# Value product with 32-column weights, and other sites for attention and routing

## The chip, the cores and the metric

One core of a Trainium2 chip runs the whole program. The metric is the device time of one execution in microseconds (us), as the median of several runs. The engines are TensorE (PE in the profile, with its weight loads on a line of their own, PEld), VectorE (DVE), ScalarE (ACT), GpSimd (POOL) and SyncE (SP, which here only issues DMAs). Each engine takes its instructions in order, and the engines wait for each other through semaphores.

## The reference

Three stages follow one another over 3072 tokens of 512 numbers. The first is attention in chunks of 32 queries: each chunk sees 8 memory keys and a window of 16 + 32 + 8 keys around itself, 64 keys in all, for 8 heads of size 64 and 4 batches of 768 tokens. The second is a dense layer with `h * cos(h)`. The third routes each token to at most one of 8 experts.

```python
for c in range(nc):                                   # attention, chunks of 32
    scores = scale * (q_c @ k_full.T)                 # k_full: 8 memory keys + the window
    a = exp(scores - max); a = a / (sum(a) + 1e-9)
    out[c] = a @ v_full                               # the value product
h = x @ w_in; g = h * cos(h); x = g @ w_out           # 512 -> 2048 -> 512
compute = x @ w_skip > 0                              # routing
e = argmax(x @ w_gate); gate = softmax(x @ w_gate)[e]
out = x + where(compute, gate * (relu(x @ w1[e]) @ w2[e]), 0)
```

## The kernel before

The 3072 tokens are 24 tiles of 128. Three tiles make a block, so there are 8 blocks. All products of the dense layer run in three passes on split numbers (a high part, a low part): 12 matmuls of 384 columns for one of the 16 slices of `h` (`up`, line 686), and 9 matmuls of 512 columns for its way back (`down`, line 700).

In block B, f runs over the 16 slices. TensorE does `up(f)`, then site 2f, then `down(f-2)`, then site 2f+1. A site is a place at which a step of the attention of the next block or of the routing of the block before is put in. Lists at the top of the file (`ATTENTION`, `ROUTER`) say which step goes to which of the 32 sites, and all engines walk the same lists, each doing its part. Steps at one site go in alphabetical order.

Between `up(f)` and `down(f)` the slice goes back and forth: ACT copies `h` twice out of PSUM (`take_h`, lines 866 and 867), DVE takes off whole turns (`fraction`, lines 1094 and 1096), ACT takes the sine (`cosine`, line 890), DVE multiplies (`g_of`, line 1089), ACT makes the high part (`g_high`, line 876) and DVE the low part (`g_low`, line 1100), for which `down(f)` waits. ACT does per f: `take_h(f)`, site 2f, `g_high(f-1)`, `cosine(f)`, site 2f+1. DVE does per f: `g_of(f-1)`, site 2f, `fraction(f)`, `g_low(f-1)`, site 2f+1. In block 0 ACT and DVE also split the weights, one part per f after site 2f+1: ACT makes a high part (lines 826 and 830), then DVE the low part (lines 977 and 983). In f = 1 of the next block ACT copies the finished result of a block out of PSUM after `cosine(1)` (`take_y`, line 898, three tiles); `down` of the new block may write there only after that.

The steps of attention for one tile are `scores` (PE 606: 32 matmuls in the code and 64 in the trace, with weights of 64 rows by 32 columns and 64 moving columns; DVE 1001 and 1006: maximum and difference, into `probs`), `exp` (ACT 839, which needs another function table than the sine, so that two table loads go with it), `sum` (DVE 1013 to 1019: sum, reciprocal, scaling), `probs` (PE 621: 4 transposes into a bank of PSUM; ACT 843 copies them to `probsT`), `values` (PE 642: again 32 in the code and 64 in the trace, with weights of 64 by 64 and 32 moving columns, in pairs on two corners of the array) and `x` (ACT 849 and DVE 1023: high and low part of the layer's input). The steps of routing are `x1` (PE 654: 4 transposes of a finished tile; DVE 1037 copies), `logits` (PE 664: small matmuls of 9 columns; DVE 1040 copies), `route`, `rexp` and `gate` (DVE, ACT, DVE).

`probs`, `x1` and `logits` share one PSUM bank, `turn`. Each of them on TensorE waits until the use before it has been copied out (`t_free`).

The prologue does the attention of block 0 by a list of its own (`PROLOGUE`), with the steps `w_in`, which split the first weights. The loads of tiles 0 to 2, of `w_in` and of `w_out` are issued by SP in one row at the start. `up(0)` of block 0 waits for the last `x` of the prologue. In the prologue `scores` of a tile writes `s_ps`, so it waits until DVE has read the scores of the tile before (`s_free`).

Of the kernel before, what the change touches and what calls it, by code (L numbers as in the profile page):

```python
# [29 lines left out]
P = 128  # L30
# [7 lines left out]


ATTENTION = []  # L40
for _j, _b in enumerate((0, 10, 20)):
    ATTENTION += [(_b + 1, "scores", _j), (_b + 2, "exp", _j), (_b + 3, "sum", _j), (_b + 5, "probs", _j),
                  (_b + 7, "values", _j), (_b + 8, "x", _j)]
ROUTER = [(4, "x1", 0), (5, "logits", 0), (7, "x1", 1), (8, "logits", 1), (24, "x1", 2),
          (25, "logits", 2), (26, "route", 0), (27, "rexp", 0), (28, "gate", 0)]


PROLOGUE = [("scores", 0), ("scores", 1), ("exp", 0), ("sum", 0), ("exp", 1), ("probs", 0), ("values", 0),
            ("sum", 1), ("x", 0), ("scores", 2), ("exp", 2), ("probs", 1), ("values", 1), ("w_in", 0), ("sum", 2),
            ("x", 1), ("probs", 2), ("values", 2), ("w_in", 1), ("x", 2), ("w_in", 2)]  # L50
SPLIT_FIRST = 3
T_STEPS = ("probs", "x1", "logits")

# [16 lines left out]
def program(nc, qk, v, w_in, w_out, w_skip, w_gate, w1, w2, out, x_mid):  # L70
# [25 lines left out]
    with ctx:  # L96
# [201 lines left out]
        def wait(eng, s, n):  # L298

            if not isinstance(n, int) or n > 0:  # L300
                eng.wait_ge(s, n)
# [27 lines left out]
        def is_first(B):  # L329
            return isinstance(B, int) and B == -1  # L330

        def probs_bank(B):
            return h_ps[:, 0, :] if is_first(B) else turn[:, 0, :]

        def x_bank(B, j):
            return y_ps[:, j, :] if is_first(B) else s_ps[:, 0, :]
# [67 lines left out]
        def _(sp):  # L404
            def load_qk(tile, to_q, to_k, ld):
                sp.dma_start(to_q, qk[bass.ds(tile, 1), :, 0:HP * P].rearrange("a p n -> (a p) n")).then_inc(ld, 16)
                sp.dma_start(to_k, qk[bass.ds(tile, 1), :, HP * P:].rearrange("a p n -> (a p) n")).then_inc(ld, 16)
# [19 lines left out]
                sp.dma_start(out[rows, :], x1[:, j, :]).then_inc(x1_st[j], 16)  # L427

            load_qk(0, flat(q_sb), flat(k_sb), qk_ld)
            load_v(0, flat(v_sb), v_ld)  # L430
            load_qk(1, flat(q_pre[:, 0]), flat(k_pre[:, 0]), pre_qk_ld[0])
            load_v(1, flat(v_pre[:, 0]), pre_v_ld[0])
            load_in(0)
            load_qk(2, flat(q_pre[:, 1]), flat(k_pre[:, 1]), pre_qk_ld[1])
            load_v(2, flat(v_pre[:, 1]), pre_v_ld[1])
            for n in range(1, 4):
                load_in(n)
# [145 lines left out]
        def _(pe):  # L583
# [3 lines left out]
            def attend(B, half, step, j):  # L587
                T = tile_of(B, j)
                ahead = is_first(B) and j > 0
                if step == "scores":  # L590
                    if ahead:
                        pe.wait_ge(pre_qk_ld[j - 1], 32)
                    else:
                        pe.wait_ge(qk_ld, 32 * loads_of(B, j))

                    wait(pe, s_free, T)
                    if not is_first(B):
                        pe.wait_ge(x_free, T)
                    carry(pe)
                    queries = q_pre[:, j - 1, :, :] if ahead else q_sb[:, :, :]  # L600
                    windows = k_pre[:, j - 1, :, :, :] if ahead else k_sb[:, :, :, :]
                    for hp in range(HP):
                        for par in range(2):
                            rows = slice(par * WIN, (par + 1) * WIN)
                            for c in range(CPT):
                                last = pe.matmul(  # L606
                                    s_ps[c * CHUNK:(c + 1) * CHUNK, par, hp * WIN:(hp + 1) * WIN],
                                    queries[rows, hp, c * CHUNK:(c + 1) * CHUNK],
                                    windows[rows, hp, c, :],
                                    start=True, stop=True)  # L610
                    last.then_inc(s_full, 1)
                elif step == "probs":
                    if is_first(B):
                        wait(pe, first_free, j)
                    else:
                        turn_is_free(B, step, j)

                    pe.wait_ge(norm_done, T + 1)
                    to = probs_bank(B)
                    for hp in range(HP):  # L620
                        last = pe.transpose(to[:, hp * P:(hp + 1) * P],  # L621
                                            probs[:, par_of(half, j), hp, :, :].rearrange("p a k -> p (a k)"), ident[:, :])
                    last.then_inc(first_full if is_first(B) else t_full, 1)
                elif step == "values":

                    wait_probs_taken(pe, B, j)
                    if ahead:
                        pe.wait_ge(pre_v_ld[j - 1], 16)
                    else:
                        pe.wait_ge(v_ld, 16 * loads_of(B, j))  # L630

                    if not is_first(B):
                        pe.wait_ge(s_free, T + 1)
                    carry(pe)
                    to = x_bank(B, j)
                    windows = v_pre[:, j - 1, :, :] if ahead else v_sb[:, :, :]
                    for hp in range(HP):
                        for c in range(CPT):
                            for par in range(2):
                                rows = slice(par * WIN, (par + 1) * WIN)  # L640
                                first = hp * P + c * CHUNK
                                last = pe.matmul(  # L642
                                    to[par * HD:(par + 1) * HD, first:first + CHUNK],
                                    windows[rows, c, hp * HD:(hp + 1) * HD],
                                    probsT[rows, hp, c * CHUNK:(c + 1) * CHUNK], start=True, stop=True)
                    last.then_inc(v_full, 1)

# [324 lines left out]
        def _(dve):  # L972
# [12 lines left out]
            def attend(B, half, step, j):  # L985
                T = tile_of(B, j)
                t = (BT + j) if half == 0 else j
                if step == "scores":
                    dve.wait_ge(s_full, T + 1)
                    sc = s_ps[:, :, 0:HP * WIN].rearrange("p a (h k) -> p a h k", k=WIN)  # L990

                    if t == 0:
                        e = s_ps[0:CHUNK, :, 0:HP * WIN].rearrange("p a (h k) -> p a h k", k=WIN)
                        dve.memset(e[:, :, :, NMEM:NMEM + LEFT], MASKED).then_inc(masked, 1)
                    if t == TPB - 1:
                        e = s_ps[P - CHUNK:P, :, 0:HP * WIN].rearrange("p a (h k) -> p a h k", k=WIN)
                        dve.memset(e[:, :, :, WIN - RIGHT:WIN], MASKED).then_inc(masked, 1)
                    if t in (0, TPB - 1):

                        dve.wait_ge(masked, mask_count(B, half, t))  # L1000
                    dve.tensor_reduce(row_max[:, :, :], sc, AX.X, ALU.max).then_inc(max_done, 1)
                    dve.wait_ge(max_done, T + 1)
                    if not (isinstance(T, int) and T < 2):
# [295 lines left out]
```

## Time and profile before

| | us |
|---|---|
| median of 3 runs | 922.83 |
| lowest, highest | 921.09, 925.05 |
| the profiled execution | 920.39 |
| its span, first to last instruction | 918.7 |
| PE busy | 841.1 (92%) |
| PE weight loads busy | 745.2 (81%) |
| DVE busy | 525.8 (57%) |
| ACT busy | 468.6 (51%) |

Stretches of the trace, in us from the start of the span: the prologue ends at 33.99, when `up(0)` of block 0 starts; block 0 goes on to 112.9, when `up(0)` of block 1 starts; blocks 1 to 6, which have both attention and routing, and block 7, which has routing alone, end at 693.8 with the last `take_y`; the sort of the tokens and the experts follow. A profiled line gives the start, the length, the engine, the line of the kernel, the tiles and how many instructions are merged in it; the length runs to the end of the last of them. Matmuls overlap, so one that lasts 0.33 us can be followed by the next after 0.17 us.

### The profile page before, as it was taken

The page shows a single profiled execution, that of the slowest core. Times are in us where ns is not written, and L with a number is a line of the kernel's source. Part 1 is how long each engine was busy: PE and PEld are TensorE (multiplying, and loading weights), DVE is VectorE, ACT ScalarE, POOL GpSimd, SP SyncE. Part 2 cuts the span into 40 slices and gives each one's busy share as a digit, 9 for nine tenths or more (in the row PEclk, how much of TensorE's full clock was granted, in tenths as well). Part 3 has the DMA queues.
Part 4 walks back from the last instruction along what each step waited for, and adds up shares of the span by engine and source line. Part 5 has one row for each costly group of instructions (what it writes and reads, how often), then busy time and mean ns, then how long its engine had stood idle before and what let it go on. Part 6 is the DMA issues. An engine that isn't in the chain of part 4 may idle for free.

```text
span 918.7 us, 20139 instructions
## 1 busy us (share of the span) xinstructions
PE 841.1 (92%) x7922; PEld 745.2 (81%) x7923; DVE 525.8 (57%) x1030; ACT 468.6 (51%) x809; POOL 49.4 (5%) x57
## 2 busy tenths in 40 slices
PE   4799999999999999999999999999994688999995
PEld 3788878887987887788878878888983587999994
DVE  3577655545556455455545564554457576666664
ACT  2566655555556455555555564554443255444442
POOL 0000000000000000000000000000011211111110
PEclk9999999999999999999999999999997799999998
DMA  9811131112113110311121122002016355665653
GB/s 345 286 59 41 42 106 57 59 59 93 59 59 100 63 59 26 104 59 59 56 95 59 56 96 69 24 1 70 1 36 217 115 215 212 227 214 217 221 195 113
DMA packets 40685, 97.38 MB, mean 106 GB/s; under 512 B 5852, under 2 KB 5852, under 8 KB 40608
## 3 DMA queue, kind: packets, MB, share of 16 engines
q1 hardware_dynamic: 37632, 90.21, 28.6%
q0 software_dynamic: 2976, 6.05, 1.8%
q8 instruction: 60, 0.98, 0.5%
q14 instruction: 17, 0.14, 0.0%
HBM read 82.34 MB, written 16.79 MB: 108 GB/s over the span
## 4 chain that ended last, share of the span: by engine, by line
PE 77%; DVE 7%; ACT 7%; issue 4%; DMA 3%; POOL 1%; SPq 0%; ACTq 0%; POOLq 0%; DVEq 0%
PE h_ps L686 26%; PE y_ps L700 24%; PE h_ps L787 8%; PE y_ps L802 7%; PE s_ps L642 5%; ACT L839 2%; DMA xg<-x_mid,idx_from 2%; PE s_ps L606 2%; PE turn L621 1%; ACT L890 1%; PE turn L654 1%; ACT us L867 1%; PE y_ps L642 1%; DMA k_pre<-qk 1%; PE turn L664 1%
## 5 line engine op out<-in xcount | busy, mean ns | idle before, releaser
L686 PE MATMUL h_ps<-xT_hi,in_hi 128*128 128x384 f32 x512 | 179.2, 350 | 2.6 <-DVE xT_lo L1023 1.4
L686 PE MATMUL h_ps<-xT_hi,in_lo 128*128 128x384 f32 x512 | 172.8, 337 | 0.0
L686 PE MATMUL h_ps<-xT_lo,in_hi 128*128 128x384 f32 x512 | 172.4, 337 | 0.0
L866 ACT ACTIVATE hs<-h_ps 128x384 f32<-128x384 f32 x128 | 62.7, 490 | 199.8 <-PE h_ps L686 199.8
L700 PE MATMUL y_ps<-out_hi,g_hi 128*128 128x512 f32 x384 | 151.9, 396 | 4.8 <-DVE g_lo L1100 4.8
L700 PE MATMUL y_ps<-out_hi,g_lo 128*128 128x512 f32 x384 | 151.8, 395 | 0.0
L700 PE MATMUL y_ps<-out_lo,g_hi 128*128 128x512 f32 x384 | 151.3, 394 | 0.0
L1094 DVE TENSOR_SCALAR whole<-us 128x384 f32<-128x384 f32 x128 | 47.2, 368 | 124.2 <-ACT us L867 124.2
L686 PEld LDWEIGHTS h_ps<-xT_hi,in_hi 128*128 128x128 f32 x512 | 96.7, 189 | 8.3 <-issue 1.6
L890 ACT ACTIVATE us<-us 128x384 f32<-128x384 f32 x128 | 67.2, 525 | 68.8 <-DVE us L1096 68.5
L686 PEld LDWEIGHTS h_ps<-xT_lo,in_hi 128*128 128x128 f32 x512 | 96.8, 189 | 2.5
L686 PEld LDWEIGHTS h_ps<-xT_hi,in_lo 128*128 128x128 f32 x512 | 96.5, 188 | 0.0
L1100 DVE TENSOR_TENSOR g_lo<-hs,g_hi 128x384 fp32r<-128x384 f32 x128 | 70.8, 553 | 28.7 <-ACT g_hi L876 28.7
L700 PEld LDWEIGHTS y_ps<-out_hi,g_hi 128*128 128x128 f32 x384 | 72.1, 188 | 18.1 <-DVE g_lo L1100 6.2
L700 PEld LDWEIGHTS y_ps<-out_hi,g_lo 128*128 128x128 f32 x384 | 72.0, 188 | 15.6
L700 PEld LDWEIGHTS y_ps<-out_lo,g_hi 128*128 128x128 f32 x384 | 72.1, 188 | 11.9
L787 PE MATMUL h_ps<-xgT_hi,w_hi 128*128 128x256 f32 x256 | 73.6, 287 | 3.8 <-DVE xgT_lo L1228 1.4
L1089 DVE TENSOR_TENSOR hs<-hs,us 128x384 f32<-128x384 f32 x128 | 71.0, 554 | 8.6 <-ACT us L890 2.2
L1096 DVE TENSOR_TENSOR us<-us,whole 128x384 f32<-128x384 f32 x128 | 71.5, 559 | 4.4
L876 ACT ACTIVATE g_hi<-hs 128x384 fp32r<-128x384 f32 x128 | 67.3, 526 | 12.7 <-DVE hs L1089 12.7
L787 PE MATMUL h_ps<-xgT_lo,w_hi 128*128 128x256 f32 x256 | 73.0, 285 | 0.0
L787 PE MATMUL h_ps<-xgT_hi,w_lo 128*128 128x256 f32 x256 | 72.9, 285 | 0.0
(147 smaller groups left out, 1243.7 us busy)
## 6 DMA issues: line engine op xcount, KB each, us to landing
raw<-w SPq DMA_DIRECT2D x72, 512.0 KB, 5.4
k_sb<-qk SPq DMA_DIRECT2D x22, 512.0 KB, 4.6
v_sb<-v SPq DMA_DIRECT2D x22, 512.0 KB, 3.5
x_mid<-x SPq DMA_DIRECT2D x24, 256.0 KB, 3.7
out<-x SPq DMA_DIRECT2D x24, 256.0 KB, 3.7
q_sb<-qk SPq DMA_DIRECT2D x22, 256.0 KB, 2.7
in_raw<-w_in SPq DMA_DIRECT2D x4, 1024.0 KB, 14.7
out_raw<-w_out SPq DMA_DIRECT2D x4, 1024.0 KB, 15.2
```

Source lines behind the costliest of these rows:

```text
L642: last = pe.matmul(to[par * HD:(par + 1) * HD, first:first + CHUNK], windows[rows, c, hp * HD:(hp + 1) * HD], probsT[rows, hp, c * CHUNK:( ...
L686: last = pe.matmul(h_ps[:, f % 2, 0:BN], w[:, dc, f * P:(f + 1) * P], x[:, half, dc, :], start=(n == 0), stop=(n == 3 * DC - 1))
L700: last = pe.matmul(y_ps[:, j, :], g[:, f % RING, j * P:(j + 1) * P], w[:, f, :], start=(f == 0 and n == 0), stop=(f == FT - 1 and n == 2))
L787: last = pe.matmul(h_ps[:, g % 2, (f % 2) * SLOT:(f % 2 + 1) * SLOT], w[:, dc, f * P:(f + 1) * P], x[:, dc, :], start=(n == 0), stop=(n == ...
L802: last = pe.matmul(y_ps[:, a, :], g[:, f, a * P:(a + 1) * P], w[:, f, :], start=(f == 0 and n == 0), stop=(f == EFT - 1 and n == 2))
L866: act.activation(hs[:, f % 2, :], h_ps[:, f % 2, 0:BN], ACT.Copy)
L876: act.activation(g_hi[:, f % RING, :], hs[:, f % 2, :], ACT.Copy).then_inc(ghi_done, 1)
L890: act.activation(us[:, f % 2, :], us[:, f % 2, :], ACT.Sin, scale=TWO_PI).then_inc(cos_done, 1)
L1089: dve.tensor_tensor(hs[:, f % 2, :], hs[:, f % 2, :], us[:, f % 2, :], ALU.mult).then_inc(g_done, 1)
L1094: dve.tensor_scalar(whole[:, :], us[:, f % 2, :], ROUND, ROUND, ALU.add, ALU.subtract).then_inc(whole_done, 1)
L1096: dve.tensor_tensor(us[:, f % 2, :], us[:, f % 2, :], whole[:, :], ALU.subtract).then_inc(frac_done, 1)
L1100: dve.tensor_tensor(g_lo[:, f % RING, :], hs[:, f % 2, :], g_hi[:, f % RING, :].bitcast(F32), ALU.subtract).then_inc(glo_done, 1)
```

## The change

It does four things. The value product of each tile is cut into 64 matmuls of the code (128 as the trace counts) with weights of 64 by 32, four in a row on four different pieces of the array (two column groups for each half of the rows), where it had 32 (64) with weights of 64 by 64; what is computed stays the same. Attention and routing in the blocks move to other sites; `x` shares its site with `values`, and no two uses of `turn` are now nearer than two sites. In the prologue the scores of tile 1 go to `h_ps`, and `scores` of tile 2 comes before `values` of tile 0, with other moves in the list; the transposed probabilities go to `turn`. The first loads come in the order q and k of tile 0, q and k of tile 1, v of 0, q and k of 2, v of 1, `w_in` 0, v of 2.

```diff
-for _j, _b in enumerate((0, 10, 20)):
-    ATTENTION += [(_b + 1, "scores", _j), (_b + 2, "exp", _j), (_b + 3, "sum", _j), (_b + 5, "probs", _j),
-                  (_b + 7, "values", _j), (_b + 8, "x", _j)]
-ROUTER = [(4, "x1", 0), (5, "logits", 0), (7, "x1", 1), (8, "logits", 1), (24, "x1", 2),
-          (25, "logits", 2), (26, "route", 0), (27, "rexp", 0), (28, "gate", 0)]
-
-
-PROLOGUE = [("scores", 0), ("scores", 1), ("exp", 0), ("sum", 0), ("exp", 1), ("probs", 0), ("values", 0),
-            ("sum", 1), ("x", 0), ("scores", 2), ("exp", 2), ("probs", 1), ("values", 1), ("w_in", 0), ("sum", 2),
-            ("x", 1), ("probs", 2), ("values", 2), ("w_in", 1), ("x", 2), ("w_in", 2)]
+for _j, _b in enumerate((4, 12, 20)):
+    ATTENTION += [(_b, "scores", _j), (_b + 1, "exp", _j), (_b + 3, "sum", _j), (_b + 5, "probs", _j),
+                  (_b + 7, "values", _j), (_b + 7, "x", _j)]
+ROUTER = [(5, "x1", 0), (7, "logits", 0), (11, "x1", 1), (15, "logits", 1), (19, "x1", 2),
+          (23, "logits", 2), (24, "route", 0), (25, "rexp", 0), (26, "gate", 0)]
+
+
+PROLOGUE = [("scores", 0), ("scores", 1), ("exp", 0), ("sum", 0), ("exp", 1), ("probs", 0), ("scores", 2), ("values", 0),
+            ("sum", 1), ("exp", 2), ("probs", 1), ("x", 0), ("values", 1), ("sum", 2), ("w_in", 0), ("probs", 2),
+            ("x", 1), ("values", 2), ("x", 2), ("w_in", 1), ("w_in", 2)]
...
         def probs_bank(B):
-            return h_ps[:, 0, :] if is_first(B) else turn[:, 0, :]
+            return turn[:, 0, :]
+
+        def scores_banks(B, j):
+            return h_ps if is_first(B) and j == 1 else s_ps
...
             load_qk(0, flat(q_sb), flat(k_sb), qk_ld)
+            load_qk(1, flat(q_pre[:, 0]), flat(k_pre[:, 0]), pre_qk_ld[0])
             load_v(0, flat(v_sb), v_ld)
-            load_qk(1, flat(q_pre[:, 0]), flat(k_pre[:, 0]), pre_qk_ld[0])
+            load_qk(2, flat(q_pre[:, 1]), flat(k_pre[:, 1]), pre_qk_ld[1])
             load_v(1, flat(v_pre[:, 0]), pre_v_ld[0])
             load_in(0)
-            load_qk(2, flat(q_pre[:, 1]), flat(k_pre[:, 1]), pre_qk_ld[1])
             load_v(2, flat(v_pre[:, 1]), pre_v_ld[1])
...
-                    wait(pe, s_free, T)
-                    if not is_first(B):
+                    if is_first(B):
+                        wait(pe, s_free, j - 1)
+                    else:
+                        pe.wait_ge(s_free, T)
                         pe.wait_ge(x_free, T)
...
                         for c in range(CPT):
-                            for par in range(2):
+                            for quarter in range(4):
+                                par = quarter // 2
                                 rows = slice(par * WIN, (par + 1) * WIN)
+                                part = hp * HD + (quarter % 2) * CHUNK
                                 first = hp * P + c * CHUNK
                                 last = pe.matmul(
-                                    to[par * HD:(par + 1) * HD, first:first + CHUNK],
-                                    windows[rows, c, hp * HD:(hp + 1) * HD],
+                                    to[quarter * CHUNK:(quarter + 1) * CHUNK, first:first + CHUNK],
+                                    windows[rows, c, part:part + CHUNK],
                                     probsT[rows, hp, c * CHUNK:(c + 1) * CHUNK], start=True, stop=True)
```

On DVE the `scores` step reads the bank that `scores_banks` gives and has one more wait, for `s_free` of the tile before, which DVE itself raised.

## Rows read from the trace of the kernel before

**Rows 1.** The page: busy time of the engines, and the granted clock in 40 slices.

```profile
PE 841.1 (92%) x7922; PEld 745.2 (81%) x7923; DVE 525.8 (57%) x1030; ACT 468.6 (51%) x809; POOL 49.4 (5%) x57
...
PEclk9999999999999999999999999999997799999998
```

**Rows 2.** Waits of TensorE: us in total, times, the longest.

```profile
PE turn L654 <- ACT x L898: 9.0, 6, 1.5
PE turn L621 <- DVE lg L1040: 8.2, 12, 1.0
...
PE y_ps L700 <- DVE g_lo L1100: 4.8, 4, 2.3
```

**Rows 3.** Order of time, 288 to 298 us, ACT and PE: start, length, engine, line.

```profile
288.01 0.49 ACT L866 ACTIVATE hs<-h_ps 128x384 f32<-128x384 f32 x1 [2.66 <-PE h_ps L686]
...
288.90 1.28 ACT L839 ACT_TABLE_LOAD   x1
290.20 0.63 ACT L839 ACTIVATE probs<-probs 128x512 f32<-128x512 f32 x1
...
291.83 0.34 PE L686 MATMUL h_ps<-xT_hi,in_lo 128*128 128x384 f32 x1
...
292.99 1.55 ACT L898 ACTIVATE x<-y_ps 128x512 f32<-128x512 f32 x3
...
293.70 0.65 PE L654 MATMUL turn<-ident,x 128*128 128x128 f32 x4 [1.53 <-ACT x L898]
...
296.36 0.44 PE L664 MATMUL turn<-wr,x1T 128*32 128x9 f32 x32
...
297.18 0.65 PE L621 MATMUL turn<-ident,probs 128*128 128x128 f32 x4 [0.38 <-DVE lg L1040]
```

**Rows 4.** Order of time, 50 to 57 us: a value product at the higher clock.

```profile
52.80 2.06 PE L642 MATMUL s_ps<-probsT,v_sb 64*64 64x32 f32 x64
```

**Rows 5.** Groups of TensorE by form: busy us, mean ns of one.

```profile
L642 PE MATMUL s_ps<-probsT,v_sb 64*64 64x32 f32 x1344 | 43.2, 220 | 0.0
L606 PE MATMUL s_ps<-k_sb,q_sb 64*32 64x64 f32 x1408 | 19.2, 228 | 5.2 <-DMA k_sb<-qk 5.2
```

**Rows 6.** Scores of 63.37 us, first stretch: us, PE and PEld busy (instructions).

```profile
63.36:63.61 0.25, 0.24 (x32) 0.24 (x33) 1.00 0.00 0
```

**Rows 7.** Order of time in the prologue.

```profile
5.23 1.17 PE L606 MATMUL s_ps<-k_sb,q_sb 64*32 64x64 f32 x64 [5.23 <-DMA k_sb<-qk]
...
9.18 1.17 PE L606 MATMUL s_ps<-k_pre,q_pre 64*32 64x64 f32 x64 [2.78 <-DMA k_pre<-qk]
10.39 0.69 DVE L1001 TENSOR_REDUCE row_max<-s_ps 128x8 f32<-128x512 f32 x1 [2.28 <-PE s_ps L606]
...
11.73 0.68 DVE L1013 TENSOR_REDUCE row_sum<-probs 128x8 f32<-128x512 f32 x1
...
13.62 1.11 PE L621 MATMUL h_ps<-ident,probs 128*128 128x128 f32 x4 [3.27 <-DVE probs L1019]
...
28.95 3.62 PE L642 MATMUL y_ps<-probsT,v_pre 64*64 64x32 f32 x64 [0.78 <-ACT probsT L843]
...
33.99 0.69 PE L686 MATMUL h_ps<-xT_hi,in_hi 128*128 128x384 f32 x1 [1.41 <-DVE xT_lo L1023]
```

**Rows 8.** Order of time, 40 to 46 us, block 0 with its weight splits.

```profile
40.50 1.05 ACT L830 ACTIVATE out_hi<-out_raw 128x1024 fp32r<-128x1024 f32 x1
...
41.58 1.23 DVE L983 TENSOR_TENSOR out_lo<-out_raw,out_hi 128x1024 fp32r<-128x1024 f32 x1 [0.43 <-ACT out_hi L830]
...
42.72 0.55 DVE L1089 TENSOR_TENSOR hs<-hs,us 128x384 f32<-128x384 f32 x1
43.19 0.35 DVE L1094 TENSOR_SCALAR whole<-us 128x384 f32<-128x384 f32 x1
...
45.30 0.50 PE L700 MATMUL y_ps<-out_hi,g_hi 128*128 128x512 f32 x1 [2.28 <-DVE g_lo L1100]
...
45.97 0.53 ACT L890 ACTIVATE us<-us 128x384 f32<-128x384 f32 x1
```

More of the change, by code:

```diff
@@ L594, in attend @@
                         pe.wait_ge(qk_ld, 32 * loads_of(B, j))
-                    wait(pe, s_free, T)
-                    if not is_first(B):
+                    if is_first(B):
+                        wait(pe, s_free, j - 1)
+                    else:
+                        pe.wait_ge(s_free, T)
                         pe.wait_ge(x_free, T)
                     carry(pe)
+                    to = scores_banks(B, j)
                     queries = q_pre[:, j - 1, :, :] if ahead else q_sb[:, :, :]
@@ L606, in attend @@
                                 last = pe.matmul(
-                                    s_ps[c * CHUNK:(c + 1) * CHUNK, par, hp * WIN:(hp + 1) * WIN],
+                                    to[c * CHUNK:(c + 1) * CHUNK, par, hp * WIN:(hp + 1) * WIN],
                                     queries[rows, hp, c * CHUNK:(c + 1) * CHUNK],
@@ L989, in attend @@
                     dve.wait_ge(s_full, T + 1)
-                    sc = s_ps[:, :, 0:HP * WIN].rearrange("p a (h k) -> p a h k", k=WIN)
+                    banks = scores_banks(B, j)
+                    sc = banks[:, :, 0:HP * WIN].rearrange("p a (h k) -> p a h k", k=WIN)
                     if t == 0:
-                        e = s_ps[0:CHUNK, :, 0:HP * WIN].rearrange("p a (h k) -> p a h k", k=WIN)
+                        e = banks[0:CHUNK, :, 0:HP * WIN].rearrange("p a (h k) -> p a h k", k=WIN)
                         dve.memset(e[:, :, :, NMEM:NMEM + LEFT], MASKED).then_inc(masked, 1)
                     if t == TPB - 1:
-                        e = s_ps[P - CHUNK:P, :, 0:HP * WIN].rearrange("p a (h k) -> p a h k", k=WIN)
+                        e = banks[P - CHUNK:P, :, 0:HP * WIN].rearrange("p a (h k) -> p a h k", k=WIN)
                         dve.memset(e[:, :, :, WIN - RIGHT:WIN], MASKED).then_inc(masked, 1)
@@ L1000, in attend @@
                         dve.wait_ge(masked, mask_count(B, half, t))
+                    wait(dve, s_free, T)
                     dve.tensor_reduce(row_max[:, :, :], sc, AX.X, ALU.max).then_inc(max_done, 1)
```

## The prediction

> **What bounds the kernel now.** I first read the page [rows 1]. TensorE is busy for 92% of the span and its clock was granted in full through the blocks, so whatever shortens TensorE's own list, or an idle stretch in it, shortens the run by as much. Next I read who it waits for [rows 2]. Two waits in the blocks stand out: six for ACT's copy of the finished block (`take_y`), 9.0 us, and twelve transposes of `probs` that wait for DVE's copy of `logits` out of the shared bank, 8.2 us. The order of time says why [rows 3]. ACT puts `exp` between `take_h(1)` and `cosine(1)`, with a table load on each side, so `take_y` starts at 292.99 and TensorE stands before `x1` of tile 0 until 293.70. At 296.36 `logits` runs, and `probs`, next at the same site, gets the bank only at 297.18. The idle figures begin at the modelled end of a matmul, while another could have started 0.17 us after the start of the last; so each wait costs 0.17 more than it shows: 9.0 + 6 x 0.17 = 10.0 us and 8.2 + 12 x 0.17 = 10.2 us. That is 1.7 + 1.7 us in each of blocks 1 to 6.
>
> **The two waits.** In the new lists `x1` of tile 0 goes behind `down(0)`. This alone gains nothing, as `down(0)` writes the banks that `take_y` empties and so waits for the same copies. What helps is that `exp` leaves f = 1. `take_h(1)` runs on ACT from 288.01 to 288.90; the fraction on DVE takes 1.0 and `cosine(1)` 0.5, so `take_y` would start at about 290.4 in place of 292.99 and end its third tile 1.55 later, at 292.0. `up(2)` makes room for the next step there too (its last matmul starts at 291.83), that step is now `scores` (0.8), and the first bank is wanted after that. So the 10.0 us go, with about 0.8 to spare for the last copy and 1.8 for the first. `x1` finds its tile ready. What is late next: nothing on TensorE. If ACT came 2.6 us later, all of it would come back.
>
> The bank: new uses of `turn` are at sites 5, 7, 9, 11, 15, 17, 19, 23, 25. Between two of them there is an `up` and a `down`, over 4 us of TensorE, against a copy that ends 0.8 to 1.2 us after its transposes. The 10.2 us go. A wait is put in ACT's and DVE's lists instead: `x` now stands at the site of `values`, so ACT waits for the product. For f = 5 I walked the engines from the end of `up(5)`: ACT is done with `cosine(5)` at +2.5, the product at +4.1 (`down(3)` 2.1, product 1.9), `x` on ACT at +4.8 and on DVE at +5.5; behind it are queued `take_h(6)`, wanted at +6.4, and on DVE `x1` and `g_of(5)`, done by +6.8, before the next fraction at +7.4. Nobody waits. `scores` of the next tile needs the bank of `x` at +6.4 and has it at +5.5. The tightest place is f = 12: `sum` of tile 2, then eight small steps of `route` (1.8 us), then the fraction and `g_low(11)` end about 4.5 us after `up(12)`, and `down(11)` starts at +4.6. Cost 0, at most 0.5 a block. The sum for both: -20.2 us, between -20.2 and -14.
>
> **The value product.** Now 64 matmuls take 2.06 us, the last one's own 0.22 included, so 1.84 from first to last start, 29 ns each [rows 4, 5]. No row has weights of 64 by 32 with 32 columns. The nearest is `scores`, weights of 64 by 32 with 64 columns: 32 of its 64 are out in the first 0.25 us [rows 6], though the whole burst lasts 0.86 us, 0.64 from first to last start. So the second half takes 0.39 us, 12 ns each. I read this as a stock of 32 pairs of load and matmul that stands ready when the burst begins, and a supply that then sets the pace. The supply costs between 12 ns a pair (0.39 / 32) and 20 (0.64 / 32, if it starts with the burst). For 128 that is 0.64 + 64 x 12 = 1.41 us to 0.64 + 64 x 20 = 1.92, against 1.84. I take 17 ns, nearer to the upper end, since the first places in the stock come free as soon as the burst begins: 1.73 us, 0.11 less. In blocks 1 to 6 that is 18 x 0.11 = -2.0 us, between -7.7 and +1.4. The lowest end would be without a supply limit: 8 ns a pair as in [rows 6], 1.02 us, so -14.8 us; I keep it as a rival.
>
> **The prologue.** Here the steps hang on each other [rows 7]. Before: scores of tile 1 at 9.18, after their loads; `sum` ends and the transposes start at 13.62; up to `up(0)` at 33.99 there follow product, scores 2, product, product. The new order loads q and k of tile 1 before v of 0. Between the first scores, which wait for their keys, and the second, which wait for theirs, 3.9 us pass for 1.3 MB; v of 0 is 0.5 of it, so they land 1.5 us earlier, at about 7.7. Scores 1 to `h_ps` do not wait for DVE, which is free at 8.1. DVE then ends scores 1 at 10.3 (twice 0.7 after them) and sum 0 at 12.2 (1.85, as from 11.73 to the transposes), and the transposes take 1.1 (now into `turn`). Scores 2 run on TensorE under ACT's copy and end at 14.2. Product 0 ends by 16.2. DVE reads scores 2 (1.4) and makes sum 1 (1.85) until 17.7: transposes 18.8, copy 19.5, product 1; ACT's `x` 0 at 20.1, DVE's 20.8, sum 2 at 22.6, transposes 23.8, copy 24.5, product 2 until 26.5, `x` 2 until 27.9, `up(0)` at 28.0. That is -6.0 us. It takes 1.9 us for the lower-clock product, now 3.6; with 2.6 it is -5.3, as only the last product is on the path. Range -7 to -4. The first split weights are ready at 23.8.
>
> **Block 0.** This one loses. ACT and DVE split weights here, and the chain from one f to the next is `cosine` 0.53, high part 1.05, low part 1.23, `g_of` 0.55, fraction 0.95 (43.19 to its end two steps on) [rows 8]; each starts a little before the end of the last, so 4.1 us a round. TensorE's `up` and `down` take 4.2. Before, the scores on DVE hid under the high part and `exp` beside the low part. Now scores stand before the fraction (1.44 on the chain) and `exp` with its load before the high part (1.9), and the sine's load adds 0.9 in the next round. ACT's `probs` copy and `x` add 1.1 a tile. `g_low(10)` is then ready, from the start of `up(0)`, at 6.6 (first cosine) + 10 x 4.1 + 3 x 1.44 + 3 x 1.9 + 2 x 0.9 + 2 x 1.1 + 4.0 (last round to `g_low`) = 65.6 us. TensorE's own work before `down(10)` is 3.8 + 12 x 2.12 + 10 x 2.15 + 2.6 (scores) + 0.7 + 3.8 = 57.9. So it idles 7.7 us, where the trace has 3.5 in block 0 (2.3 and three smaller ones by [rows 2] in all, of which 2.4 and twice 0.55 with the overlap lie in block 0). +4 us, between 0 and +7. The shorter product gains nothing here.
>
> **The sum.** -20.2 - 2.0 - 6.0 + 4.0 = -24.2 us. The profiled execution took 920.4, 2.4 below the median of 922.8, so 896.2 on its scale and 898.6 on that of the median, which I forecast.
>
> **The rivals.**
> A, chance 0.66: as summed, 898.6, its own range 891 to 905.
> B, 0.07: no supply limit, pace 8 ns. Then -14.8 in place of -2.0: 886. For it: 32 of the scores go at that pace. Against: the same burst's other half.
> C, 0.17: the cover is too thin. `take_y` is still late, or `x` at the site of `values` holds up ACT, and half of the 20.2 stays: 908.7. For it: 0.8 us to spare in f = 2, 0.1 in f = 12, and block 0, where it does happen. Against: without splits ACT has some 2 and DVE some 3.5 of 4.2 us to do in the heaviest f.
> D, 0.04: the change does not do what it says in the blocks, as DVE becomes the bound in each: blocks 1 to 6 lose 4 each as block 0 does, which eats the 20.2: about 922 with the rest.
> E, 0.06, slower: the 29 ns of [rows 5] are the price of a pair, not of 64 columns of weights. Place: each of the 21 products in the blocks. 128 x 29 = 3.7 us, +1.9 each, +39.5 in place of -2.0, so -24.2 + 2.0 + 39.5 = +17.3: 940. It turns slower where a product costs 22.2 / 21 = 1.06 more than now, at 2.9 / 128 = 23 ns a pair. Against it: scores have as many instructions in 0.86 us, 10 ns a pair over the burst.
> The Trainium skill has a rule for this side: "TensorE: Matmul & The Clock Gate", section "Wait — 56ns, not 53.3ns?", says that matmuls never start closer than about 25 ns, however few their columns. By it a product would take 3.2 us and the kernel come out near 929; rows 5 and 6 don't bear it out.
>
> The change of sign needs 0.5%, 4.6 us, about what can be told from no change. Range: C's 908.7 and most of A must be in, the lower end between A and B: 889 to 910, which leaves out B, D and E, 0.17. Faster 0.90, same 0.04, slower 0.06.
>
> **What would show it.** A `values` burst of about 1.95 us at the higher clock (1.3 for B, 3.9 for E). No wait of `x1` for `take_y`, none of `probs` for `logits`, and no new one of `down(0)` for L898. Seven or so waits of `down` for `g_low` in block 0, none elsewhere. `up(0)` at 28.0, block 1 at 111. It would be wrong if the blocks 1 to 6 showed waits of `down` for `g_low`.

## The result, and the profile after

The changed kernel takes 887.25 us (median, 885.25 to 888.52), beside 921.96 us for the kernel before in the same comparison: a ratio of 0.9617, with a 95% interval of 0.9585 to 0.965. The forecast was 898.6 us with a range of 889 to 910. The sign was right; the gain, 34.7 us against 24.2, was larger than the range allowed.

The page of the changed kernel answers to [rows 1]. TensorE is busy 20.1 us less, and the span is 35.1 us shorter (918.7 before). So a good half of the gain shows as busy time and the rest as idle time; 18 x 0.17 = 3.1 us of the busy part belong to the 18 waits that are gone, since each wait begins inside the modelled end of a matmul. The weights of half the width show as more instructions.

```profile
span 883.6 us, 23234 instructions
...
PE 821.0 (93%) x9458; PEld 726.8 (82%) x9459; DVE 523.7 (59%) x1030; ACT 468.3 (53%) x809; POOL 49.4 (6%) x57
```

Next the waits of TensorE in the whole span, against [rows 2]: us in total, times, the longest. The waits for `take_y` (9.0) and for the copy of the logits (8.2) are gone, those for `g_low` have gone from 4.8 to 8.4, and one stands there that before had not: the value product waits 2.1 us for "issue", that is for nothing that the profile shows.

```profile
PE y_ps L708 <- DVE g_lo L1110: 8.4, 8, 1.8
...
PE y_ps L650 <- issue: 2.1, 2, 1.8
```

The windows over the stretches that the blocks cover (length, busy time and count of PE, then of PEld, DVE, ACT, POOL, granted clock, DMA share, GB/s). First before: block 0, then from `up(0)` of block 1 to the last wait for `g_low` in block 7.

```profile
33.99:112.92 78.93, 75.89 (x715) 67.26 (x715) 54.47 (x95) 53.68 (x91) 0.00 (x0) 1.00 0.22 70
112.92:687.20 574.28, 555.55 (x5484) 489.13 (x5483) 310.85 (x701) 308.80 (x581) 7.15 (x12) 1.00 0.19 60
```

And the same stretches in the changed kernel:

```profile
30.52:113.08 82.56, 75.50 (x906) 65.91 (x907) 56.57 (x99) 55.46 (x93) 0.00 (x0) 1.00 0.25 84
113.08:652.40 539.32, 539.32 (x6636) 475.74 (x6635) 308.17 (x698) 307.74 (x580) 7.14 (x12) 1.00 0.21 64
```

The second stretch is where the change pays. It falls from 574.3 to 539.3, by 35.0 us, and in the changed kernel TensorE is busy for all of it. Busy time falls by 555.55 - 539.32 = 16.2 and idle time by 18.7. The prologue gives 3.5 (33.99 to 30.52), and block 0 takes 3.6 back (78.93 to 82.56).

The burst of the value product in a block, in order of time (start, length, line, tiles, count); it answers to [rows 4]:

```profile
140.68 1.29 PE L650 MATMUL s_ps<-probsT,v_sb 64*32 64x32 f32 x128
141.90 0.66 PE L662 MATMUL turn<-ident,x 128*128 128x128 f32 x4
```

128 matmuls pass in 1.29 us, the last one's own 0.20 included: 1.10 us from first to last start, 8.6 ns each, where I had 17 at 128 and 12 at the least. The next instruction starts 1.22 us after the first. Before, that was 134.15 to 136.13, 1.98 us. So a product costs 0.77 less in the blocks (a block of blocks 1 to 6 is 2.32 us shorter for its three products) and not 0.11.

The prologue's last product, the last link of a chain in which everything waits for everything [rows 7]:

```profile
25.11 0.43 PE L650 MATMUL y_ps<-probsT,v_pre 64*32 64x32 f32 x15 [0.78 <-ACT probsT L851]
27.35 1.75 PE L650 MATMUL y_ps<-probsT,v_pre 64*32 64x32 f32 x113 [1.81 <-issue]
30.52 0.69 PE L694 MATMUL h_ps<-xT_hi,in_hi 128*128 128x384 f32 x1 [1.41 <-DVE xT_lo L1033]
```

It stops after 15 of its 128 matmuls and goes on 1.8 us later, although its data is there.

### The profile page after: what moved, and what is told of

Read it like the earlier page. It is cut to its first block and busy times, and to the rows that moved or that the text cites. A ratio compares the mean times of both kernels' runs of the same rounds, so it can differ in the third digit from the quotient of the medians.

```text
span 883.6 us, 23234 instructions
## 1 busy us (share of the span) xinstructions
PE 821.0 (93%) x9458; PEld 726.8 (82%) x9459; DVE 523.7 (59%) x1030; ACT 468.3 (53%) x809; POOL 49.4 (6%) x57
## 5 line engine op out<-in xcount | busy, mean ns | idle before, releaser
L708 PEld LDWEIGHTS y_ps<-out_hi,g_hi 128*128 128x128 f32 x384 | 72.1, 188 | 24.2 <-DVE g_lo L1110 10.9
## 6 DMA issues: line engine op xcount, KB each, us to landing
in_raw<-w_in SPq DMA_DIRECT2D x4, 1024.0 KB, 14.8
out_raw<-w_out SPq DMA_DIRECT2D x4, 1024.0 KB, 14.8
```

The costliest lines, as they stand in the source:

```text
L708: last = pe.matmul(y_ps[:, j, :], g[:, f % RING, j * P:(j + 1) * P], w[:, f, :], start=(f == 0 and n == 0), stop=(f == FT - 1 and n == 2))
```

## The experiments

My theory after the result: the two waits, block 0 and the prologue are about as reckoned; the value product was mis-sized. The rivals for the 11 us that were missing in the sum: that `take_y` and the bank had cost more than 20.2, that the prologue gave more, or that the parts help each other.

**One part of the change at a time.** First only the value product, on the kernel before.

```diff
-                            for par in range(2):
+                            for quarter in range(4):
+                                par = quarter // 2
+                                part = hp * HD + (quarter % 2) * CHUNK
```

> The kernel before with the value product alone in weights of 64 by 32. Theory: the array sets the pace, not a supply of instructions; the product takes 1.10 us from first to last start as in the changed kernel, 0.77 less with what follows, in the 18 bursts of blocks 1 to 6: -13.8 us, and up to -4 more in the prologue: 904 to 908. Rival (my prediction's step): a supply of 17 ns a pair, burst 1.7 us, -2 to -4 us in all: 918 to 920.

Measured: 905.17 us (902.62 to 905.85), ratio 0.9828 (0.9811 to 0.9845). The two waits stand in this kernel as they did before:

```profile
PE turn L656 <- ACT x L900: 9.0, 6, 1.5
PE turn L621 <- DVE lg L1042: 8.2, 12, 1.0
```

So the product by itself is worth 16.0 us (the kernel before took 921.20 in this comparison; the spans differ by 17.7), where the forecast gave it 2.0.

The other sites alone, with the lists of the change and all else as before:

> The kernel before with the sites of attention and routing in the blocks alone changed. Theory: the two waits of blocks 1 to 6 go (-20.2 us), block 0 loses 3 to 4 us to waits for g_low, prologue unchanged: -16 to -18, 904 to 906. Rival: part of what was seen in the changed kernel needs the shorter product too, as x waits at the same site as values; then stalls of TensorE stay in blocks 1 to 6 and the gain is under 12 us.

Measured: 905.42 us (903.24 to 907.4), ratio 0.983 (0.9804 to 0.9856). No wait for `take_y` or for the logits is left, and `down` waits eight times for `g_low`:

```profile
PE y_ps L700 <- DVE g_lo L1100: 8.0, 8, 1.8
```

That is 15.8 us less. In the profile blocks 1 to 6 are 20.7 us shorter, of which 0.9 is a pause told of below, and block 0 is 4.2 longer. Both terms of the forecast hold.

The prologue alone (its list, its order of loads, `h_ps` for scores 1, `turn` for the probabilities):

> The kernel before with the new prologue alone (list, banks, order of the loads), old sites and 64 by 64 weights. Theory: the stall of 1.8 us in the last product of the changed kernel's prologue is a late load of instructions, more likely with twice as many of them; with 64 by 64 weights it is away, the products take 3.6 us, and up(0) starts at 28.5 to 30: -4 to -5.5 us. Rival: the reordering itself brings only what the changed kernel showed, 3.5 us, and the stall stays.

Measured: 919.48 us (916.34 to 921.98, 10 runs), ratio 0.9979 (0.9962 to 0.9995). `up(0)` starts at 30.79, 3.2 earlier than before, and none of the products stops on its way:

```profile
25.75 3.62 PE L648 MATMUL y_ps<-probsT,v_pre 64*64 64x32 f32 x64 [0.78 <-ACT probsT L849]
30.79 0.69 PE L692 MATMUL h_ps<-xT_hi,in_hi 128*128 128x384 f32 x1 [1.41 <-DVE xT_lo L1031]
```

The 3.62 us of this product stand against 0.43 + 1.81 + 1.75 in the changed kernel: there the stop eats what the faster product gives (it ends at 29.10, this one at 29.37). The stop is away, as expected, but `up(0)` came later than the 28.5 to 30 that I expected. The spans of the profiled executions differ by 3.6 us, the medians by 1.7 (0.5 to 3.5 by the interval).

**The change without its value product** (sites and prologue new, weights of 64 by 64):

> The changed kernel with the value product back in 64 by 64 weights. Theory: the parts add up, so this loses the 13.8 us of 18 bursts, less what the prologue gives back: about 900 to 902. Rival: with the product longer by 0.77 us, ACT's x at its site holds up take_h and TensorE waits for g_low in blocks 1 to 6: 904 or more.

Measured: 900.95 us (899.34 to 903.92), ratio 0.9791 (0.9765 to 0.9817). The product is worth 13.7 us on top of the rest (14.1 by the spans) and 16.0 by itself (17.7). The difference lies ahead of block 1. By itself the product makes the prologue 1.5 shorter (`up(0)` at 32.51) and block 0 by 2.4, about its 3 x 0.77, although the last product stops there too, for 1.2 us. With the rest of the change the prologue gains only 0.2 by it (30.52 for 30.72): in the new list the transposes of tile 1 start at 18.41 with the shorter product of tile 0, since they wait for DVE, and at 18.34 with the longer one, so that nothing is gained there, and the stop takes what the last product gives. In block 0 the chain through ACT and DVE takes most of it (82.56 for 83.35). This kernel is also the test of the forecast's sum without its value term, -22.2: it is 20.3 us shorter than the kernel before by the medians and 21.0 by the spans. The rest of the sum came out right to within 2 us, and the prologue gave 2.7 less than its term.

**Is it the order of the matmuls?** The scores went at 8 ns in the first half of their burst and 12 in the second [rows 6]. Perhaps this came from the order in which they visit the array. Here the two halves of the rows take turns inside each column group, where four groups of one half came first and then four of the other:

```diff
-                        for par in range(2):
-                            rows = slice(par * WIN, (par + 1) * WIN)
-                            for c in range(CPT):
+                        for c in range(CPT):
+                            for par in range(2):
+                                rows = slice(par * WIN, (par + 1) * WIN)
```

> The changed kernel, scores with the two halves of the rows taking turns inside the four column groups, in place of four groups of one half and then four of the other. Theory: the 12 ns a pair in the second half of a scores burst come from that order, not from a supply; in turns the burst falls from 0.64 us (first to last start) to about 0.45 to 0.55, at 7 to 8.6 ns a pair, -1.5 to -3.5 us in all. Rival: it is a supply that binds bursts of scores, and order changes nothing: within 0.5 us of the changed kernel. A third: the order of the changed kernel is the better one and turns cost time.

Measured: 887.86 us (883.45 to 888.91), ratio 0.9606 to the kernel before, and the burst of the scores is still 0.63 us from first to last start, as in the changed kernel. This change of order does nothing, and the theory fell; other orders were not tried.

**Is there a supply limit at all?** If a stock of 32 stood ready and a supply of 17 ns (12 at the least) set the pace behind it, a burst of scores of twice the length would show it. Here every scores step is issued twice in a row, with the same result.

```diff
+                    for _again in range(2):
```

> The changed kernel with every matmul of scores issued twice, the same results written twice, 128 in a burst where there were 64. It prices the step of the prediction that failed. Theory: the 12 ns a pair that I took from the second half of a burst of 64 hold one pause when the stock runs out, and after it pairs come at 8.3 ns; the burst then takes 0.64 + 64 x 8.3 = 1.17 us from first to last start, and the kernel loses 18 x 0.53 = 9.5 us in blocks 1 to 6 and up to 3 more elsewhere. My prediction's terms: 17 ns a pair, 1.73 us, +19.6 us; its lower end 12 ns, 1.41 us, +13.9 us.

Measured: 927.59 us (924.96 to 930.95, 10 runs), ratio 1.0045 (1.0027 to 1.0063), 40.3 more than the changed kernel and far more than I expected by any pace. The burst in a block:

```profile
144.52 1.49 PE L613 MATMUL s_ps<-k_sb,q_sb 64*32 64x64 f32 x128
145.94 0.50 PE L709 MATMUL y_ps<-out_hi,g_hi 128*128 128x512 f32 x1
```

1.27 us from first to last start, 9.9 ns each; my supply gave 1.73 (1.41 at the least). Two windows from the middle of it (length, busy time and count, clock, DMA share, GB/s) show no slowing, and the same in the changed kernel's value product. First the scores, then the product:

```profile
144.82:145.14 0.32, 0.32 (x55) 1.00 0.00 0
145.14:145.46 0.32, 0.32 (x60) 1.00 0.00 0
```

```profile
140.94:141.22 0.28, 0.28 (x56) 1.00 0.00 0
141.22:141.50 0.28, 0.28 (x58) 1.00 0.00 0
```

These counts include matmuls that were under way when the window began (about 20), so they serve for the evenness alone; the pace is that of the whole bursts. A supply of 17 or 12 ns is refuted.

The single starts in the traces, which the views merge, say what the 12 ns were. In the burst of [rows 6] every eighth matmul starts at 0, 80, 136, 192, 267, 414, 481 and 547 ns, the last at 642. So there is a hold-up behind the 33rd, where eight take 147 ns, and a small one at the end; between them eight take 67 ns. In the doubled burst the second 64 take 0.64 us like the first. The value product of the changed kernel has 63 to 67 ns for eight, but for two places (84 and 87). Both kinds of matmul thus go at about 8.4 ns between hold-ups; what makes the hold-ups of the scores stays open.

18 x 0.63 us in blocks 1 to 6, beside the 0.79 that the scores' 64 take from start to the next instruction, are 11.3. The other 29 us of this kernel's loss against the changed one (887.25) are, for the most part, the second thing that it showed. The prologue alone lost 17.3 (`up(0)` at 47.8), by waits of TensorE between 5 and 48 us that no data explains, 18.4 in all:

```profile
PE y_ps L651 <- issue: 12.7, 3, 5.5
...
PE s_ps L613 <- issue: 3.6, 1, 3.6
...
PE h_ps L613 <- issue: 2.1, 1, 2.1
```

In the whole span the second of these is larger, so it stops in the blocks too (7.8 us in five waits):

```profile
PE s_ps L613 <- issue: 11.4, 6, 3.6
```

Two of the stops of the prologue, in order of time:

```profile
22.82 0.87 PE L613 MATMUL s_ps<-k_pre,q_pre 64*32 64x64 f32 x38 [3.61 <-issue]
...
29.75 0.76 PE L651 MATMUL y_ps<-probsT,v_sb 64*32 64x32 f32 x39 [4.88 <-issue]
```

The records of the DMA queue that brings instructions (its kind is "instruction") have a transfer of 16 KB at 10.06, 20.38, 27.17, 36.94 and 42.53, and TensorE goes on at 12.50, 22.82, 29.75, 39.21 and 45.51: 2.3 to 3.0 us behind each. From one stop to the next it is the same count each time: 127, 128, 127 and 127 matmuls, with as many weight loads. In the changed kernel one transfer stands at 24.95, and the product that stops at 25.5 goes on at 27.35, 2.4 us behind; from its stop in the product before (0.31, at 21.11) it is again 127 matmuls. So TensorE had run out of instructions. The page of the changed kernel gives the total of that queue:

```profile
q8 instruction: 71, 1.16, 0.5%
```

It is packets, MB and share; before it is 60 packets and 0.98 MB, without a stop in the prologue, and with doubled scores 84 and 1.38. More instructions in the same time: this is the price that the narrow weights do have, but it is paid in stops and not in ns per matmul.

**Do other transfers lengthen these stops?** The first loads keep the DMA engines full (some 390 GB/s between 20 and 32 us). Here the loads of `w_out` wait until those of the attention have landed:

> The changed kernel with all loads of w_out issued after the prologue's third product has been made, so that the transfers ahead of it end earlier. Theory: the stall of 1.8 us inside the third product (15 of its matmuls out, then nothing) is a load of instructions that lands late behind saturated transfers; with the transfers done by about 23 us it shrinks to under 0.5 us and up(0) starts at about 28.5 in place of 30.5. The split of w_out may then be late in block 0 and take the gain back, so the time itself may be unchanged. Rival: the stall is none of the transfers' doing and stays at 1.8 us.

Measured: 886.88 us (885.48 to 890.06), ratio 0.9617. The stop is still 1.81:

```profile
27.18 1.75 PE L650 MATMUL y_ps<-probsT,v_pre 64*32 64x32 f32 x113 [1.81 <-issue]
```

But the transfers stayed full until 26.3, past the place of the stop, so the edit did not clear what it was to clear. This says nothing for or against; it stays open.

**Fewer instructions ahead of the stop.** On the kernel of the last experiment (block 0 with its old sites), the product of tile 1 in the prologue has weights of 64 by 64 again, so 128 fewer instructions (64 pairs) stand ahead of the product of tile 2.

```diff
+                    wide = is_first(B) and j == 1
+                    size = HD if wide else CHUNK
```

> The changed kernel with the old sites in block 0, and in the prologue the product of tile 1 alone in 64 by 64 weights, which takes 128 instructions out of the stream ahead of the product of tile 2. Theory: that product stalls because the instructions behind its 15th matmul are asked for only at 24.9 us and can run 2.4 us later; with 128 fewer ahead of it the boundary moves out of it, it takes 2.1 us without a pause, and up(0) starts at 29.3 or sooner in place of 30.5: about 880, against 881.2 with the old sites in block 0 alone. Rival: the pause is tied to the product itself and stays; then up(0) is at 30.5 or later and nothing is gained.

Measured: 881.2 us (878.07 to 884.94, 6 runs), ratio 0.9552 (0.9523 to 0.9581). The stop moved back by 64 matmuls, as many as were taken out, from behind the 15th to behind the 79th:

```profile
25.62 1.28 PE L657 MATMUL y_ps<-probsT,v_pre 64*32 64x32 f32 x79 [0.78 <-ACT probsT L858]
27.60 0.90 PE L657 MATMUL y_ps<-probsT,v_pre 64*32 64x32 f32 x49 [0.69 <-issue]
```

It hangs on the place in the instruction stream and not on the data: half the theory is right. The other half, that a gain would come of it, isn't: in the kernel it stands on the stop was 2.34, and here it is 0.69, but the transfer comes no sooner (25.08 for 24.95) and TensorE goes on no sooner (27.60 for 27.38). Only fewer matmuls are left behind the stop, 49 for 113, and the product ahead takes 3.95 us against 3.10. `up(0)` comes 0.6 earlier (29.91 for 30.55), and the median is the same (881.24).

**Is the cover of `take_y` what I said?** My reason was that `exp` leaves f = 1. Here `scores` and `exp` of tile 0 go back to sites 1 and 2, and nothing else:

```diff
+ATTENTION = [(1 if s == "scores" and j == 0 else 2 if s == "exp" and j == 0 else n, s, j) for n, s, j in ATTENTION]
```

> The changed kernel with scores and exp of tile 0 back at sites 1 and 2. Theory: exp with its two table loads between take_h(1) and cosine(1) delays take_y by 2.6 us, and down(0) then stands where x1 stood: 1.2 to 1.7 us in each of 6 blocks, +7 to +10 us against the changed kernel, less up to 2 in block 0. Rival: moving x1 behind down(0) is what removed the wait; then no change in blocks 1 to 6.

Measured: 893.69 us (892.78 to 896.84), ratio 0.9688 (0.9649 to 0.9727): 6.4 more than the changed kernel. The wait comes back at `down(0)`, as `x1` no longer stands ahead of it (waits, then order of time in block 3):

```profile
PE y_ps L710 <- ACT x L908: 8.9, 6, 1.5
```

```profile
279.77 0.63 ACT L849 ACTIVATE probs<-probs 128x512 f32<-128x512 f32 x1
...
280.84 1.28 ACT L900 ACT_TABLE_LOAD   x1
...
282.56 1.56 ACT L908 ACTIVATE x<-y_ps 128x512 f32<-128x512 f32 x3
...
283.19 0.50 PE L710 MATMUL y_ps<-out_hi,g_hi 128*128 128x512 f32 x1 [1.45 <-ACT x L908]
```

It is the table load and `exp` ahead of `cosine(1)` that make the copy late, and the site of `x1` has no part in it. The six waits cost 8.9 + 6 x 0.17 = 9.9 us. The last `down` of block 7 starts only 7.6 us later than in the changed kernel (666.2 for 658.6), since block 1 begins 2.9 us earlier (110.22 for 113.08): the prologue is 0.5 shorter here, and in block 0 the old place of `exp` is the better one.

**Is the bank what I said?** `logits` goes back to the site of `probs` (9 and 25), the rest of the routing's last steps two sites on:

```diff
-ROUTER = [(5, "x1", 0), (7, "logits", 0), (11, "x1", 1), (15, "logits", 1), (19, "x1", 2),
-          (23, "logits", 2), (24, "route", 0), (25, "rexp", 0), (26, "gate", 0)]
+ROUTER = [(5, "x1", 0), (9, "logits", 0), (11, "x1", 1), (15, "logits", 1), (19, "x1", 2),
+          (25, "logits", 2), (26, "route", 0), (27, "rexp", 0), (28, "gate", 0)]
```

> The changed kernel with logits of tiles 0 and 2 at the sites of probs (9 and 25), directly before them in the shared bank, and route, rexp, gate two sites later. Theory: the waits of probs for the copy of logits come back, 0.55 and up to 1.2 us a block, +7 to +10.5 us against 887. Rival: they had come from the place of the copy on DVE behind other steps and not from the shared site; then under +3 us.

Measured: 892.13 us (890.16 to 893.52), ratio 0.9657 (0.9628 to 0.9686): 4.9 more than the changed kernel, between my theory and its rival. All twelve waits are back, but none is long:

```profile
PE turn L627 <- DVE lg L1050: 4.2, 12, 0.4
```

Reckoned as for [rows 2], that is 4.2 + 12 x 0.17 = 6.2 us, against 10.2 before. Blocks 1 to 6 are 5.4 us longer than in the changed kernel, 0.7 of it the pause told of below. (The last `down` starts 7.1 later, but 1.6 of that is in block 7, at whose end the granted clock was 0.5 for 3.4 us.) The difference to before lies at site 25. There, before, `probs` waited 0.97, since DVE came late to the logits: its copy for `x1` at site 24 (0.68) was ahead of them, and the fraction and `g_low` behind that copy. Before, then this kernel:

```profile
179.29 0.68 DVE L1037 COPY x1T<-turn 128x512 f32<-128x512 f32 x1
...
181.22 0.16 DVE L1040 COPY lg<-turn 128x9 f32<-128x9 f32 x1
```

```profile
176.87 0.44 PE L672 MATMUL turn<-wr,x1T 128*32 128x9 f32 x32
...
177.61 0.66 PE L627 MATMUL turn<-ident,probs 128*128 128x128 f32 x4 [0.30 <-DVE lg L1050]
```

With `x1` at site 19 DVE copies the logits in time, and what is left is the 0.3 that any use of the bank costs the next. So the gain at the bank has two causes where I had one: 5 to 6 us are the bank itself, and 4 are the copy of `x1` on DVE. The second is read from these rows; no run moved `x1` of tile 2 alone.

**A kernel that beats both.** Block 0 loses on the new sites. It alone gets the old ones, blocks 1 to 6 the new:

```diff
+BLOCK0 = []
+for _j, _b in enumerate((0, 10, 20)):
+    BLOCK0 += [(_b + 1, "scores", _j), (_b + 2, "exp", _j), (_b + 3, "sum", _j), (_b + 5, "probs", _j),
+               (_b + 7, "values", _j), (_b + 8, "x", _j)]
```

> The changed kernel, block 0 alone with the old attention sites. Theory: block 0 loses 3.6 us in the changed kernel because scores stand before the fraction and exp before the weight split; with the old sites its stalls fall from some 9 us to under 5 and the time by 3 to 4.5 us against the changed kernel (887): 883 to 884. Rival: block 0 is slower because it starts earlier than its weights are split; then the old sites bring under 1 us.

Measured: 881.24 us (879.84 to 883.69), ratio 0.9554 (0.9517 to 0.959), 6.0 less than the changed kernel.

```profile
PE y_ps L713 <- DVE g_lo L1115: 4.8, 4, 2.3
```

The waits for `g_low` are those of before again [rows 2]. Block 0 takes 76.57 us (30.55 to 107.12), 6.0 less. The gain passes the 3.6 that block 0 had lost, since with the old sites block 0 also keeps what the shorter product gives (3 x 0.77). One thing else differs in the two profiles: TensorE's lower clock ends at 33.4 here and at 36.0 in the changed kernel. With the scores in the other order it ended at 34.4, and block 0 was as long as in the changed kernel (82.45 for 82.56), so this can be only a small part of the 6.0.

## Why the prediction was wrong, and where it was right

**What bounds the kernel:** right. TensorE's list and its waits carried all of the gain; in blocks 1 to 6 the changed kernel has no idle time of TensorE left.

**The two waits, -20.2:** right in size. The sites alone took 20.7 - 0.9 = 19.8 off blocks 1 to 6, and the windows of after leave 35.0 - 18 x 0.77 = 21.1 for these waits and for a pause of 1.3 ahead of block 4 (between the matmuls at 364.26 and 365.82) in the kernel before, of which the changed kernel has 0.1. I had not put it in the sum. It stands ahead of block 4 in all thirteen kernels here, with 0.1 to 1.5 us, and in each of them a transfer of 16 KB of instructions stands 2.6 to 3.3 us ahead of the block's first matmul (363.04 for 365.82 before, 345.34 for 347.93 after). So it looks like the stops of the prologue; no run tested that. No new wait stands in its place, neither the copy of `take_y` nor `x` at the site of `values` (rival C). The reason for `take_y` is shown by the run that puts `exp` back. For the bank it was incomplete: 0.3 of each wait is the bank's, and the rest of the long ones came, by the rows, of DVE's copy of `x1` ahead.

**The value product, -2.0:** this is the step that failed. It measured 18 x 0.77 = -13.8. The mechanism that I took, a stock of 32 and a supply of 12 to 20 ns behind it, isn't there: the doubled scores have 128 pairs of the same scores at 9.9 ns, the change has 128 pairs at 8.6, and the slow half of a burst of scores is two hold-ups among starts at full pace. The cause of the misreading is that I drew a rate from the second half of one burst, whose ends are not sharp in a view by windows, and then took the mean over the whole burst, 20, as the other end. And when I had to choose, I chose the value nearer to the worse end on an argument about the stock that no row bore. The right row stood beside it: the 8 ns of the first 32 pairs [rows 6], rival B. B's -14.8 is within 1.0 of what came, and the whole sum with -13.8 in place of -2.0 is -36.0, 886.8 on the scale of the median, where 887.25 was measured. That it meets so closely is in part luck: the prologue gave 2.5 less than in the sum, and the pause, which the sum did not have, 1.3 more. B had a chance of 0.07; with two rates in the same burst and none for a longer one, the rate that needs no further mechanism deserved as much as the one that does, and the range should have reached down past its 886.

The rule of the Trainium skill that I weighed ("TensorE: Matmul & The Clock Gate", section "Wait — 56ns, not 53.3ns?"), no start closer than about 25 ns, isn't borne out by any burst here: 8.6 and 9.9 ns over 128 starts on small pieces of the array. Rival E falls with it.

**The prologue, -6.0:** right in kind, too large: -3.5. `up(0)` was put at 28.0 and came at 30.52. The step that failed is the last one, "product 2 until 26.5". The steps ahead of it ran 0.6 to 0.8 late (scores 1 at 8.38 for 7.7, the last product at 25.11 for 24.5), since the loads landed later, and the product then stopped for 1.8 us for want of instructions, a cost for which my sum had no term. The prologue alone shows it by its absence: with half the instructions the product runs through.

**Block 0, +4.0:** right, +3.6. I put the stalls of `down` at 7.7; the seven waits for `g_low` in block 0 are 6.6 + 7 x 0.17 = 7.8, and two short waits of `scores` for the bank of `x`, which the sum did not have, make it 8.6. That is 5.1 more than before (3.5), and the product was shorter by 3 x 0.77. What lacks to the 3.6 is about what TensorE's lower clock costs at the start of the block, where it lasts 5.4 us against 3.3 before. The chain through ACT and DVE set the time, as said: where the lower clock was 1.6 us shorter, TensorE waited longer instead. The kernel with block 0 on its old sites confirms it from the other side.

**The sum:** -20.2 and -13.8, with -3.5, +3.6 and -1.3 for the pause, make -35.2, and the span fell by 35.1.

## What to carry to other kernels

A burst of small matmuls is priced by the closest starts that the trace shows for the same shape of weights; a slower supply is a rival until a longer burst shows it. A mean over half a burst can hide a hold-up among starts at full pace. Halving the width of the weights and doubling the count can pay where neighbours then fall on different pieces (here by 0.77 us a product), and its hidden price is the instruction stream: look at the instruction queue and at waits for "issue" in short dense stretches, the prologue above all. When steps are moved between sites, treat a block whose side engines carry more work (here block 0) on its own.

## What the runs showed of the hardware

- Matmuls on small pieces of the array overlap far more than I had expected. With weights of 64 by 64 and 32 columns, two in a row, 64 start 29 ns apart; with 64 by 32, four in a row, 128 start 8.6 ns apart; scores of 64 by 32 with 64 columns start 9.9 ns apart. A burst of 128 is as fast in its second half as in its first.
- In the prologue 128 matmuls of 64 by 32 take 2.0 us against 1.29 in the blocks, and 64 of 64 by 64 take 3.62 against 2.06. In the kernel before and the changed one the profile prints a granted clock of 1.00 there, yet its records of the clock begin only at 37.3 and 36.0 us, and just there the matmuls of 384 columns go from one start in 0.32 us to one in 0.17. In the kernel with block 0 on its old sites the records begin earlier, and the same 113 matmuls of the last product, which take the same 1.75 us, have a granted clock of 0.50, the lower level (1.2 GHz):

```profile
27.38:29.13 1.75, 1.75 (x113) 1.61 (x113) 0.00 (x0) 0.00 (x0) 0.00 (x0) 0.50 1.04 406
```

- TensorE can run dry of instructions. Dense bursts of small matmuls are where it was seen: a transfer of 16 KB of instructions starts, and TensorE goes on 2.3 to 3.0 us later, then for 127 or 128 matmuls with their weight loads. This cost 2.1 us in the changed kernel and 18.4 in the prologue of the kernel with doubled scores.
